# Raw logits of a second batch: three float32r products of 256 columns in place of plain float32 ones, at a later place of the period

### What is the reference?

```python
qn = q / (norm(q, axis=1) + 1e-6)          # norms over the 6080 tokens
kn = k / (norm(k, axis=1) + 1e-6)
s = kn.transpose(0, 2, 1) @ qn / tau       # 256 x 256 logits for each batch
a = softmax(s, axis=-1)
x = (v @ a).reshape(12160, 256)
for w_in, w_out in two_layers:             # 256 x 2048 and 2048 x 256
    h = maximum(x @ w_in, 0)
    x = (h * h) @ w_out
```

### What was edited?

The four plain matmuls of a half become twelve float32r matmuls, three for each (high x high, high x low, low x high). The parts that they read are new: ACT copies `raw` to a high part (`split_raw`, 128x1024), DVE subtracts it for the low part. They lie in memory that is idle at the time: in `x_parts` (shared with `xf[:, 4:8]`) at p = 0, 1, 2, and in `w_parts` and `v_parts` (shared with `wst` and `v_sb`) at p = 4, 6, 7. In PE's order the block goes from behind d11 to a place between the second half of d12 and p3. ACT's square moves from `beside_mid` to `beside_late` and waits for the low part; DVE's add is in `beside_late` at every step. SP's load_v of p = 0 waits until the block of the step before has been used.

```diff
+        def raw_parts(k):
+            if k % QUADS < 3:
+                return x_parts[:, 4:6, :], x_parts[:, 6:8, :]
+            return w_parts[:, :, :], v_parts[:, :, :]
...
                 if p == 0 and u + 1 < LAYER:
+                    if raw_half(step - 1) is not None:
+                        sp.wait_ge(raw_used, raw_half(step - 1) + 1)
                     load_v(u + 1, 0)
...
-            def raw_logits(m):
+            def raw_logits(m, hi, lo):
                 np_ = TP if m // 2 == FULL else P
-                pe.wait_ge(raw_loaded, 32 * (m + 1))
+                pe.wait_ge(raw_lo, m + 1)
                 for j in range(2):
+                    q_cols = slice(j * C, (j + 1) * C)
                     for ib in range(CB):
-                        cols = slice(j * C + ib * P, j * C + (ib + 1) * P)
-                        mm = nc.tensor.matmul(ps_t[:, ib * C:(ib + 1) * C], raw[0:np_, 1, cols],
-                                              raw[0:np_, 0, j * C:(j + 1) * C],
-                                              start=m == 0 and j == 0 and ib == 0, stop=m == RAWS - 1 and j == 1,
-                                              skip_group_check=True)
+                        k_cols = slice(j * C + ib * P, j * C + (ib + 1) * P)
+                        ps = ps_t[:, ib * C:(ib + 1) * C]
+                        nc.tensor.matmul(ps, hi[0:np_, 1, k_cols], hi[0:np_, 0, q_cols],
+                                         start=m == 0 and j == 0 and ib == 0, stop=False, skip_group_check=True)
+                        nc.tensor.matmul(ps, hi[0:np_, 1, k_cols], lo[0:np_, 0, q_cols], start=False, stop=False,
+                                         skip_group_check=True)
+                        mm = nc.tensor.matmul(ps, lo[0:np_, 1, k_cols], hi[0:np_, 0, q_cols], start=False,
+                                              stop=m == RAWS - 1 and j == 1, skip_group_check=True)
                 mm.then_inc(raw_used, 1)
...
             def beside(k):
-                if raw_half(k) is not None:
-                    raw_logits(raw_half(k))
...
                     d12(k - 1, 1)
+                if raw_half(k) is not None:
+                    raw_logits(raw_half(k), *raw_parts(k))
                 if up:
                     p3(k)
...
+            def split_raw(m, hi):
+                np_ = TP if m // 2 == FULL else P
+                act.wait_ge(raw_loaded, 32 * (m + 1))
+                act.wait_ge(x_lo, len(PIECES) * (m_pair[m] + 1))
+                act.wait_ge(w_lo, QUADS)
+                wait(act, raw_used, m)
+                copy(hi[0:np_, :, :], raw[0:np_, :, :]).then_inc(raw_hi, 1)
+
             def square_raw(m):
                 np_ = TP if m // 2 == FULL else P
-                act.wait_ge(raw_used, m + 1)
+                act.wait_ge(raw_lo, m + 1)
...
             def beside_mid(k):
                 u, p = divmod(k, QUADS)
                 if raw_half(k) is not None:
-                    square_raw(raw_half(k))
+                    split_raw(raw_half(k), raw_parts(k)[0])
...
                 if k == SOFT:
                     keep_logits()
+                if raw_half(k) is not None:
+                    square_raw(raw_half(k))
...
+            def split_raw(m, hi, lo):
+                np_ = TP if m // 2 == FULL else P
+                dve.wait_ge(raw_hi, m + 1)
+                low(lo[0:np_, :, :], raw[0:np_, :, :], hi[0:np_, :, :]).then_inc(raw_lo, 1)
...
             def beside_mid(k):
                 u, p = divmod(k, QUADS)
-                if raw_half(k) is not None and p in (0, 1, 7):
-                    add_raw(raw_half(k))
+                if raw_half(k) is not None:
+                    split_raw(raw_half(k), *raw_parts(k))
...
-                if raw_half(k) is not None and p in (2, 4, 6):
+                if raw_half(k) is not None:
                     add_raw(raw_half(k))
```

More of the change, by code:

```diff
@@ L97, in attention_and_two_mlps @@
         xh, xl = (xh0, xh1), (xl0, xl1)
+        with ExitStack() as early:
+            x_parts = sb("x_parts", [P, M + 1, TILE], f32r, scope=early)
         xf = sb("xf", [P, M + 1, TILE])
+        with ExitStack() as early:
+            v_parts = sb("v_parts", [P, CB, TILE], f32r, scope=early)
         v_sb = sb("v_sb", [P, CB, TILE])
@@ L105, in attention_and_two_mlps @@
         s_acc = sb("s_acc", [P, CB, C])
+        with ExitStack() as early:
+            w_parts = sb("w_parts", [P, CB, TILE], f32r, scope=early)
         wst = sb("wst", [P, M + 1, P])
@@ L137, in attention_and_two_mlps @@
         raw_loaded, raw_used, raw_sq, raw_summed = sem("raw_loaded"), sem("raw_used"), sem("raw_sq"), sem("raw_summed")
+        raw_hi, raw_lo = sem("raw_hi"), sem("raw_lo")
         sums_cleared, logits_kept = sem("sums_cleared"), sem("logits_kept")
@@ L583, in split_x @@
                 copy(xh[u % 2][:, a:b, 0:n], xf[:, B11 + a:B11 + b, 0:n]).then_inc(x_hi, 1)
+            m_pair = {raw_half(k): k // QUADS for k in range(PERIODS)}
+            def split_raw(m, hi):
[5 more added lines that the diff above has]
+                copy(hi[0:np_, :, :], raw[0:np_, :, :]).then_inc(raw_hi, 1)
             def square_raw(m):
                 np_ = TP if m // 2 == FULL else P
-                act.wait_ge(raw_used, m + 1)
+                act.wait_ge(raw_lo, m + 1)
                 nc.scalar.activation(raw[0:np_, :, :], raw[0:np_, :, :], ACT.Square).then_inc(raw_sq, 1)
```

### Where does the old version spend its time?

How to read it: one execution, slowest core, us unless ns; L and a number is a source line. 1 busy time by engine, 2 the same in 40 slices (tenths; PEclk the granted TensorE clock), 3 DMA queues, 4 the chain that set the end, 5 groups by cost and what they waited for, 6 DMA issues and landing times.

```text
span 2111.1 us, 25917 instructions
## 1 busy us (share of the span) xinstructions
PE 2073.5 (98%) x9196; PEld 1724.5 (82%) x9196; DVE 1586.8 (75%) x2429; ACT 1178.6 (56%) x2047; POOL 2.7 (0%) x9
## 2 busy tenths in 40 slices
PE   8799999999999999999999999999999999999997
PEld 7688888888888888888888788888888888888886
DVE  6787777767788777787778877777777777777775
ACT  5565555555565555555556655555555555555553
POOL 0000000000000000000000000000000000000000
PEclk9999999999999999999999999999999999999999
DMA  8302021122202011011002011011011010110111
GB/s 275 82 11 70 31 80 45 56 70 47 56 3 62 21 21 40 21 20 30 21 31 87 22 41 41 1 41 34 6 41 32 8 41 17 24 41 1 39 21 19
DMA packets 233937, 86.88 MB, mean 41 GB/s; under 512 B 203440, under 2 KB 221872, under 8 KB 231248
## 3 DMA queue, kind: packets, MB, share of 16 engines
q1 hardware_dynamic: 233808, 85.23, 15.7%
HBM read 60.29 MB, written 24.90 MB: 40 GB/s over the span
## 4 chain that ended last, share of the span: by engine, by line
PE 92%; DVE 4%; DMA 1%; ACT 1%; issue 1%; SPq 0%; DVEq 0%; ACTq 0%
PE bank L343 15%; PE bank L345 15%; PE bank L344 15%; PE bank L334 14%; PE bank L336 14%; PE bank L335 14%; PE bank L420 2%; PE bank L492 2%; PE bank L456 1%; DVE gl L727 1%; DMA raw<-in_k 1%; DVE g_sb L754 1%; DMA qk<-in_k 0%; DVE g_sb L748 0%; DVE wsl L727 0%
## 5 line engine op out<-in xcount | busy, mean ns | idle before, releaser
L343 PE MATMUL bank<-gh,oh 128*128 128x512 f32 (+1 forms) x1536 | 595.1, 387 | 1.3 <-DVE gl L727 0.7
L344 PE MATMUL bank<-gl,oh 128*128 128x512 f32 (+1 forms) x1536 | 594.9, 387 | 0.0
L345 PE MATMUL bank<-gh,ol 128*128 128x512 f32 (+1 forms) x1536 | 594.8, 387 | 0.0
L334 PE MATMUL bank<-xh,wsh 128*128 128x512 f32 (+1 forms) x1344 | 530.5, 395 | 11.5 <-DVE xl L727 7.2
L727 DVE TENSOR_TENSOR gl<-g_sb,gh 128x512 fp32r<-128x512 f32 (+1 forms) x768 | 493.5, 678 | 42.4 <-ACT gh L526 42.4
L336 PE MATMUL bank<-xh,wsl 128*128 128x512 f32 (+1 forms) x1344 | 521.3, 388 | 0.0
L335 PE MATMUL bank<-xl,wsh 128*128 128x512 f32 (+1 forms) x1344 | 521.3, 388 | 0.0
L526 ACT ACTIVATE gh<-g_sb 128x512 fp32r<-128x512 f32 (+1 forms) x768 | 459.8, 620 | 8.0 <-DVE g_sb L754 8.0
L754 DVE SCALAR_TENSOR_TENSOR g_sb<-g_sb 128x512 f32<-128x512 f32 (+1 forms) x576 | 395.4, 687 | 19.7
L526 ACT ACTIVATE p_sb<-bank 128x512 f32<-128x512 f32 (+1 forms) x384 | 227.9, 594 | 311.2 <-PE bank L336 311.0
L343 PEld LDWEIGHTS bank<-gh,oh 128*128 128x128 f32 x1536 | 288.2, 188 | 60.1 <-issue 1.9
(11 more groups left out here) (70 smaller groups left out, 844.4 us busy)
## 6 DMA issues: line engine op xcount, KB each, us to landing
v_sb<-in_v SPq DMA_DIRECT2D x160, 64.0 KB, 2.4
y_mid<-xf SPq DMA_DIRECT2D x10, 1024.0 KB, 3.9
xf<-y_mid SPq DMA_DIRECT2D x10, 1024.0 KB, 5.2
out<-xf SPq DMA_DIRECT2D x160, 64.0 KB, 2.2
raw<-in_q SPq DMA_DIRECT2D x22, 256.0 KB, 2.8
raw<-in_k SPq DMA_DIRECT2D x22, 256.0 KB, 3.4
qk<-in_q SPq DMA_DIRECT2D x10, 512.0 KB, 4.7
qk<-in_k SPq DMA_DIRECT2D x10, 512.0 KB, 5.7
```

Source lines behind the costliest of these rows:

```text
L334: nc.tensor.matmul(ps[:, 0:n], wsh[:, c, cols], ah, start=first, stop=False, skip_group_check=not first)
L343: nc.tensor.matmul(ps, oh[:, half, c, cols], gh[:, g, 0:n], start=first, stop=False)
L344: nc.tensor.matmul(ps, oh[:, half, c, cols], gl[:, g, 0:n], start=False, stop=False)
L345: return nc.tensor.matmul(ps, ol[:, half, c, cols], gh[:, g, 0:n], start=False, stop=last)
```

### How long did it take before?

| | before |
|---|---|
| median of 3 runs | 2115.04 us (2114.22 to 2116.74) |
| the profiled execution | 2112.9 us, its span 2111.1 us |
| granted TensorE clock, mean of the span | 0.996 |
| busy share of the span: PE, weight loads, DVE, ACT | 98%, 82%, 75%, 56% |
| raw logits, L420 | 192 records, from 163.0 to 525.7 us |

### What happened to the run time?

The edit saved 0.59% of the run time.

| | before | after |
|---|---|---|
| median of 4 runs | 2115.89 us | 2103.51 us (2102.23 to 2106.00) |
| the profiled execution, its span | 2112.9, 2111.1 us | 2102.2, 2100.4 us |
| ratio after / before | | 0.9941, 95% interval 0.9929 to 0.9953 |
| a period with raw logits | 11.94 us | 11.66 us |
| way from the first block of unit 1 to the last of unit 4, start to start (31 periods, 23 of them with raw logits) | 360.8 us | 349.8 us |

The change takes 0.6% off, about 12 us by the medians and 10.7 by the two profiled spans. Lines have moved: L334 to L336 are now L350 to L352, L343 to L345 are L359 to L361, the block L420 is L438, L440 and L442. On DVE the low parts L727 are L760, add12 L741 is L774, add22 L748 is L781, the transposes L767 are L800 and the add of raw L825 is L863; in the experiments some of these stand a line or two off.

A forecast was written before the change was run, and what follows sets the result against it. PE's queue and its waits were taken to bound the kernel; -6.2 (products), -4.3 (wait at p = 7) and -0.1 sum to -10.6 us, 2104.4 us against the median 2115.04. The range ran from 2101.4 to just past 2111.5.

The forecast's parts named there:

- What bounds the kernel: Whole kernel: time is what PE's queue takes, busy 98% of the span, plus the places where it stands still.
- The PE block: Raw-logit blocks on PE, 24 of them: twelve products of 0.124 us, 1.48 us for 1.74, gain 6.2 us.
- The removed term: PE's 24 old blocks of four plain products, 1.74 us each by period lengths: 41.8 us removed.
- Rival (1): Raw-logit products on PE: cost falls less than columns, 0.148 us each, block 1.78; 2111.5 us; chance 0.11.
- rival (3): Raw-logit products on PE: weight load and stream in series, 0.220 us each; 2132.2 us; chance 0.12.
- The wait at p = 7: PE in four units waits for raw's load, late through DVE's add at p = 6; 4.3 us go.
- The hand count of ACT and DVE: ACT and DVE in raw periods: added work hidden by PE's 11.68 us; at p = 3 gain 0.1 us at most.
- Rival (2): New waits on ACT or DVE, at p = 6 and p = 3: 4 us come back, 2108.4 us; chance 0.13.
- The sum: Whole kernel: -6.2 - 4.3 - 0.1 = -10.6 us, 2104.4 us against the median.

The follow-up runs named there:

- the exchange on DVE: Kernel before the change, with DVE's add of raw at p = 6 put ahead of the low part of x's last piece: 2115.09 us, ratio 0.9996.

### Why was the prediction right, point by point?

**What bounds the kernel.** Right. Taking eleven of twelve products away gave their time back (periods 11.66 to 10.34), while adding 24 x 1.2 us to DVE in the change cost 0.3 us of way and nothing that the times show.

**The PE block.** Forecast 1.48 us (0.124 a product), measured 1.43 for the block and 11.66 - 10.20 = 1.46 of the period. The row nearest in width (480 columns, 0.017 over its columns) was not the better guide; the 512-column row was: 0.120 is 0.1067 + 0.013. The 0.013 over the columns at 256 and the floor near 0.113 at 128 columns are both shown; why 480 columns take more over theirs stays open. The removed term, 1.74 by the periods, is sound, but the two starts named beside it (349.57 and 351.11) are 1.54 us apart and don't give 0.216 a record: the L334 behind a plain block has a record of 0.58 us where others have 0.39, so its start can't be read against theirs. The gain of this term is 6.7 us by the period for the 6.2 forecast, and the plain products at the new place show that it is all theirs. Rival (1), a slope straight on from 512 and 480, would have been 0.148, and is out. So is rival (3), by 0.120 against 0.220. The rule of the Trainium skill (TensorE: Matmul & The Clock Gate, Part 3, "The mechanism") that a weight load overlaps a matmul only in other row groups does not hold here: all of these use all rows, and they overlap. The N / 2.4 + 2.5 ns of the Trainium skill (TensorE: Matmul & The Clock Gate, "Back-to-back issue gap") makes an estimate of 0.109, below what any split product took.

**The wait at p = 7.** Right in size and cause. Forecast 4.3 us; the plain products at the new place beat the kernel before by 4.6 us of way, 4.3 of it at p = 7, and show no wait. Of the cause (DVE's add at p = 6 frees the buffer), the exchange on DVE shows three waits of four shrunk by 0.4 to 0.7 us; the fourth went to the load's scatter, so this is shown by the trace and not by the time.

**The hand count of ACT and DVE.** The forecast had the add end 11.2 us into p = 6 and 10.7 into p = 2. Measured: p = 6 begins at 408.99 and its add ends at 420.15, 11.2 in; p = 2 begins at 365.28 and its add ends at 375.88, 10.6 in. The low part, forecast at 6.9, ends at 415.95, 7.0 into p = 6, and the 1.5 us that PE waits for it when the block stands at 5.4 say the same. At p = 3 p3 is on time, but it has more room than the 0.3 us that the forecast gave it: add22 ends 0.8 to 1.9 us before p3 is wanted in the four units. The forecast counted from unit 3, where DVE stood 2.08 us for v; in the other three units of the kernel before it stood 0.7 to 1.0, and in the change 0 to 1.3:

```profile
293.43 1.30 DVE L800 STREAM_TRANSPOSE xf<-v_sb 128x512 f32<-128x512 f32 x2 [1.26 <-DMA v_sb<-in_v]
294.66 0.65 DVE L781 TENSOR_TENSOR g_sb<-bank,p_sb 128x512 f32<-128x512 f32 x1
```

**Rival (2), the part that was wrong.** The forecast gave DVE 0.7 us at p = 6 before PE would lose. With the low part twice the add ended 1.2 us later and PE lost nothing there. The step that failed took "add12 is late" for "PE is late". Counting on through p = 6 of unit 3 in the change: add12 feeds p5, which PE reaches 3.4 us into the period; the low part of G22 feeds d22 at 4.1 and is done by 2.3, that of G21 feeds d21 at 6.1 and is done by 4.4. So DVE can come into a period about 1.7 us late before one of these is missed. The low part of raw has more room, 7.0 for a block at 9.5, but added work in the period itself counts against it too. With the low part made three times it is this one that gives way. At p = 7 of unit 1 add12 starts 1.5 us into the period (247.15, the first product of p1 being at 245.62) instead of 0.2; the low part of G22 is done at 249.16, before d22 at 249.73, and PE waits neither there nor at d21. It waits for raw's low part, which carries the 1.3 us of the late start and the 2.5 of added work, and comes 1.1 us after the block could start. The other 0.4 of the 13.13 us were lost at the p3 before, behind add22. The runs put the limit between 1.2 and 2.5 us for added work in every raw period. The mistake gave rival (2) more weight than it was due; neither the forecast nor the range hangs on it, since the range's upper end is set by rival (1), at 2111.5.

**The sum.** -10.6 us forecast, -10.7 between the profiled spans, -11.0 on the way alone, -12.4 between the medians. That the spans meet the forecast to 0.1 us is in part luck: the product term was 0.5 us short and the waits 0.2, and what differs outside the way made up for it. Of the 1.7 us between spans and medians, 0.85 come from the median of before, which was 2115.04 in the three runs that the forecast started from and is 2115.89 in four; the rest is inside the interval, which reaches from -10 to -15 us.

### What carries over to other kernels?

Where a queue of matmuls is the bound, three float32r products in place of a plain float32 one win little (1.74 to 1.46 us for four of 256 columns), and only if the splitting is made under other work, well ahead of the block. Place the block by the time at which its operands are ready, not by where it used to stand: too early by 1.5 us cost six times what the products win here. And when an in-order engine is found late, follow its results to the first instruction of the bound engine that wants them before a price is put on it.

### What did the runs show of the hardware?

Start to start, float32r products with a 128x128 weight load of their own, at the granted clock 1.00: 512 columns 0.2267 us, 480 about 0.217, 256 0.120, 128 0.112, beside a load with one column at 0.113. I had not expected the 480-column ones to be dearer for their width (0.017 over the columns) than both their neighbours (0.013), and no run here says why. Equal loads took 1 to 2 us more in one case than in another (the eight 64 KB loads of v were issued within 4.2 or within 6.4 us; the 256 KB load of k into raw landed 3.4 or 4.7 us after its issue), which is more than several of the margins that a plan in tenths of a microsecond counts on.
